# The odd folds of a transform moved from VectorE to GpSimd, in a kernel of a 2-D transform and two expert layers

**Profile.** The page is one execution under the profiler, slowest core; times in us unless marked ns, Lnnn a source line. Parts: engine busy times, 40 slices in busy tenths (PEclk is TensorE's granted clock), DMA queues, the critical chain, the costliest instruction groups (busy, mean ns, idle before and its releaser), DMA issues.

```text
span 1354.1 us, 30708 instructions
## 1 busy us (share of the span) xinstructions
PE 1277.1 (94%) x10392; PEld 1175.9 (87%) x10393; DVE 761.8 (56%) x2029; ACT 324.8 (24%) x787; POOL 520.2 (38%) x531
## 2 busy tenths in 40 slices
PE   8998999579999999999999997999999999999996
PEld 5666888558879888889999996999999999999996
DVE  6935888878585678775443544433333334333332
ACT  1013010122322323333232331222222222222221
POOL 0000011226465656555657541612443252544411
PEclk9999555579999999999999998999999999999998
DMA  7717241022212121212222221221232121232110
GB/s 322 269 62 264 91 141 64 1 76 70 83 54 87 58 83 59 75 63 87 61 84 77 68 86 43 87 68 40 78 107 74 43 90 52 77 107 75 47 39 20
DMA packets 63129, 115.98 MB, mean 86 GB/s; under 512 B 7736, under 2 KB 45377, under 8 KB 62912
## 3 DMA queue, kind: packets, MB, share of 16 engines
q1 hardware_dynamic: 39264, 72.16, 15.5%
q0 software_dynamic: 11808, 31.03, 7.0%
q10 hardware_dynamic: 11968, 11.63, 3.2%
HBM read 81.64 MB, written 34.45 MB: 86 GB/s over the span
## 4 chain that ended last, share of the span: by engine, by line
PE 74%; DVE 11%; issue 2%; DMA 1%; ACT 1%; POOL 0%; ACTq 0%; DVEq 0%; POOLq 0%; SPq 0%
PE bank L1105 22%; PE bank L1107 22%; PE bank L1106 21%; PE bank L986 3%; PE bank L969 3%; DVE hot_r L1784 2%; PE bank L1254 1%; PE bank L1117 1%; DVE hot_q L1785 1%; DVE hot_q L1783 1%; DVE hT_low L1954 1%; DVE arena L1663 1%; DVE xT_low L1947 0%; DVE arena L1728 0%; DVE arena L1657 0%
## 5 line engine op out<-in xcount | busy, mean ns | idle before, releaser
L1105 PE MATMUL bank<-weights_high,hT_high 128*128 (+1 forms) x1328 | 388.6, 293 | 0.0
L1107 PE MATMUL bank<-weights_high,hT_low 128*128 (+1 forms) x1328 | 378.4, 285 | 0.0
L1106 PE MATMUL bank<-weights_low,hT_high 128*128 (+1 forms) x1328 | 377.2, 284 | 0.0
L1105 PE MATMUL bank<-xT_high,weights_high 128*128 128x256 f32 (+2 forms) x1072 | 335.2, 313 | 9.2 <-DVE hT_low L1954 3.7
L1107 PE MATMUL bank<-xT_high,weights_low 128*128 128x256 f32 (+2 forms) x1072 | 331.1, 309 | 0.0
L1106 PE MATMUL bank<-xT_low,weights_high 128*128 128x256 f32 (+2 forms) x1072 | 330.4, 308 | 0.0
L1106 PEld LDWEIGHTS bank<-weights_low,hT_high 128*128 128x128 f32 x1328 | 250.4, 189 | 0.0
L1105 PEld LDWEIGHTS bank<-weights_high,hT_high 128*128 128x128 f32 x1328 | 250.2, 188 | 0.1
L1107 PEld LDWEIGHTS bank<-weights_high,hT_low 128*128 128x128 f32 x1328 | 250.2, 188 | 0.0
L1105 PEld LDWEIGHTS bank<-xT_high,weights_high 128*128 128x128 f32 x1072 | 204.6, 191 | 24.5 <-DVE hT_low L1954 7.8
L1107 PEld LDWEIGHTS bank<-xT_high,weights_low 128*128 128x128 f32 x1072 | 203.9, 190 | 11.3
(11 more groups left out here) (264 smaller groups left out, 1404.4 us busy)
## 6 DMA issues: line engine op xcount, KB each, us to landing
arena<-middle ACTq DMA_DIRECT2D x44, 258.0 KB
spectrum<-arena SPq DMA_DIRECT2D x39, 256.0 KB, 2.2
arena<-in_w2a_t SPq DMA_DIRECT2D x8, 1024.0 KB, 4.8
raw<-in_w1a SPq DMA_DIRECT2D x8, 1024.0 KB
raw<-in_w2a SPq DMA_DIRECT2D x8, 1024.0 KB
raw<-in_w1b SPq DMA_DIRECT2D x8, 1024.0 KB
raw<-in_w2b SPq DMA_DIRECT2D x8, 1024.0 KB
arena<-in_x SPq DMA_DIRECT2D x4, 768.0 KB, 4.4
```

The lines of the kernel that those rows point to most:

```text
L1105: pe.matmul(out_, a[0], b[0], start=start, stop=False)
L1106: pe.matmul(out_, a[0], b[1], start=False, stop=False)
L1107: return pe.matmul(out_, a[1], b[0], start=False, stop=stop)
```

**Old kernel.**

| | before |
|---|---|
| time, median of 3 runs | 1356.13 us (1355.83 to 1356.26) |
| profiled execution, its own time | 1355.83 us |
| its span in the trace | 1354.1 us |
| TensorE (PE) busy | 1277.1 us, 94% |
| VectorE (DVE) busy | 761.8 us, 56% |
| ScalarE (ACT) busy | 324.8 us, 24% |
| GpSimd (POOL) busy | 520.2 us, 38% |

**Reference program.**

```python
X = np.fft.fft(x, axis=1)
X = np.fft.fft(X, axis=2)
x = X.real.astype(np.float32)            # (4, 2496, 256) -> 9984 tokens of 256
...
logits = x @ w_gate                      # layer 1: greedy by logit, cap = N // E tokens each
h = np.maximum(x[mask] @ w1[e], 0.0)
out[mask] = h @ w2[e]
...
e_idx = np.argmax(logits, axis=1)        # layer 2: best expert, scaled by gate and sigmoid
out[mask] = gate_w[mask, None] * eom[mask, e, None] * (np.maximum(x[mask] @ w1[e], 0.0) @ w2[e])
```

**Change tried.** The subtractions that make the odd operands are taken out of VectorE's program and put at the head of GpSimd's, one pair for each load in order of the loads; the first waits for the first even fold. VectorE's even folds move one unit earlier in its order (`FOLDS_AT`; ScalarE's edge copies follow the same table). The dummy matmuls at the start go from 24 to 30.

```diff
-SPIN_START, SPIN_LISTS, SPIN_TURN, SPIN_TABLES, SPIN_BRANCH = 24, 12, 2, 24, 4
+SPIN_START, SPIN_LISTS, SPIN_TURN, SPIN_TABLES, SPIN_BRANCH = 30, 12, 2, 24, 4
...
-        FOLDS_AT = {2: (2,), 3: (3,), 5: (4,), 6: (5,), 8: (6,), 9: (7,)}
-        ODD_AT = {0: (1,), 3: (2,), 4: (3,), 6: (4,), 7: (5,), 8: (6,), 9: (7,)}
+        FOLDS_AT = {1: (2,), 2: (3,), 4: (4,), 5: (5,), 7: (6,), 8: (7,)}
...
         @block.gpsimd
         def _(pool):
+            for n, (b, h) in enumerate(loads):
+                u = n % 2
+                c0, c1 = PARTS[h]
+                w = c1 - c0
+                pool.wait_ge(s_mir[u], 16 * (n // 2 + 1))
+                pool.wait_ge(s_low[u], 16 * (n // 2 + 1))
+                if n == 0:
+                    pool.wait_ge(s_even, 1)
+                if n:
+                    pool.wait_ge(s_odd, n)
+                pool.tensor_tensor(fdif[:, 0:w], xlow[:, u, 0:w], xmir[:, u, 0:w],
+                                   ALU.subtract).then_inc(s_g2, 1)
+                pool.wait_ge(s_g2, n + 1)
+                if n == 0:
+                    pool.memset(odd[:, :, :, 0], 0.0)
+                o = odd[:, b, c0:c1]
+                pool.tensor_tensor(o[:, :, 1:P], fdif[:, 0:w, 1:P], fdif[:, 0:w, D - 1:P:-1],
+                                   ALU.subtract).then_inc(s_odd, 1)
...
             pool.wait_ge(s_even, 2 * B)
-            pool.wait_ge(s_odd, 2 * B)
...
-            def odd_fold(n):
-
-                b, h = loads[n]
-                u = n % 2
-                c0, c1 = PARTS[h]
-                w = c1 - c0
-                if n:
-                    dve.wait_ge(s_odd, n)
-                dve.tensor_tensor(fdif[:, 0:w], xlow[:, u, 0:w], xmir[:, u, 0:w], ALU.subtract).then_inc(s_g2, 1)
-                dve.wait_ge(s_g2, n + 1)
-                o = odd[:, b, c0:c1]
-                dve.tensor_tensor(o[:, :, 1:P], fdif[:, 0:w, 1:P], fdif[:, 0:w, D - 1:P:-1],
-                                  ALU.subtract).then_inc(s_odd, 1)
...
-            dve.memset(odd[:, :, :, 0], 0.0)
             for n in range(2):
                 fold(n)
-            odd_fold(0)
             for n in range(NU):
                 joined(n)
                 for m in FOLDS_AT.get(n, ()):
                     fold(m)
-                for m in ODD_AT.get(n, ()):
-                    odd_fold(m)
```

**Effect.** Run time went up by 0.52%.

| | before | after |
|---|---|---|
| time, median | 1356.13 us (5 runs, 1355.06 to 1356.37) | 1362.31 us (5 runs, 1362.03 to 1365.91) |
| ratio | | 1.0052, 95% interval 1.0039 to 1.0065 |
| profiled execution, its own time | 1355.83 us | 1359.75 us |
| its span | 1354.1 us | 1358.0 us |
| first feature matmul (end of the transform stage) | 90.25 us | 95.59 us |

The kernel became 0.5% slower. The ratio is an estimate from the runs taken together, and so is not quite the quotient of the two medians (1.0046 here). The profiled execution is the quickest of its kernel: it lost 3.9 us where the medians differ by 6.2, but it still shows where the time of the transform stage goes.

What follows compares the result with a forecast made beforehand. The prediction took TensorE to bound the transform stage, the first 90 us, with VectorE nearly full. Removing about 0.8 us of waits, with the dummy matmuls costing nothing, gave 1356.1 - 0.8 = 1355.3 us, range 1353.7 to 1357.0.

Steps and rivals of the forecast that it cites:

- VectorE loses about 20 us of work, so even folds come earlier: Transform stage: with odd folds moved to GpSimd, VectorE's even folds come earlier and most of TensorE's 0.3 + 0.38 + 0.28 us waits goes.
- the term of -0.8 us: Transform stage: the only gain in the sum, about 0.8 us of TensorE's waits for even folds removed from 1356.1 us.
- a free engine: GpSimd in the transform stage: all eight odd folds come to 8 x 5.2 = 42 us, assuming the engine is free.
- the tail: Strongest way to slower, transform stage: TensorE waits some 3 us more, 1359 us; slower by over 0.2% had chance 0.09.
- The 0.8 us of waits that would go: Transform stage: most of TensorE's 0.3 + 0.38 + 0.28 us of waits for even folds goes, about 0.8 us.
- GpSimd's cost, 2.5 ns a column, 42 us in all: Odd folds on GpSimd: 3.8 + 1.9 us expected from 1.26 us for 512 columns; all eight 8 x 5.2 = 42 us.
- The six added dummy matmuls cost nothing: Kernel start: they take 1.5 us, but the first real matmuls still end by 14.7 us, before the fold at 14.79 us.
- VectorE now sits waiting for the third input before it joins: Transform stage: VectorE waits for the third input before joining the preceding unit's finished sums; part of the 1359 us case.
- the way to slower: Transform stage: VectorE's wait for the third input plus both engines slowing each other on the same memory; 3 us more, 1359 us.
- The stages behind are the same: After the transform stage: later stages start 0.8 us earlier and are otherwise the same.

**Why the prediction was wrong.**

It said 1355.3 us, within 1353.7 to 1357.0; measured were 1362.31 us, 0.5% slower than before (ratio 1.0052, 1.0039 to 1.0065).

The main cause: VectorE's even folds read two operands from SBUF, and such an instruction does not run while GpSimd executes a subtraction that reads SBUF. The even folds, which stayed on VectorE, went from 20.0 to 40.7 us in all. What counted were the third and fourth, between 26 and 38 us: held up three times, by 6.5 us together, the fourth ended 5.7 us late, TensorE waited for it, and the transform stage ended 5.3 us later (95.59 for 90.25 us). With GpSimd writing zeros in place of its subtractions it ended at 89.53 us. And in the kernel before, with nothing else changed, idle GpSimd given subtractions of a spare tensor made the time 0.64% longer (1.0064, 1.0045 to 1.0083), given fills of that tensor not measurably (0.9998, 0.9988 to 1.0008). Late odd operands and late reloads are no cause in the changed kernel: both waits of TensorE in it (2.86 and 2.52 us) ended with an even fold, and the third input had landed by 26.00 us, as before (26.05).

The Trainium skill states this in "SBUF — State Buffer", section "Who interferes with whom": an instruction of VectorE with two SBUF inputs contends with one of GpSimd that reads SBUF, not with one that only writes. The same page of the Trainium skill, in section "SBUF: two separate sides", says that whichever starts first has the shared ports for the whole instruction and the other "fully blocks". The runs agree: an even fold of usually 0.95 us lasted 4.06 us and ended 0.8 us behind the GpSimd instruction that it met, a GpSimd instruction of usually 3.43 us that VectorE had forestalled lasted 5.00 us, and beside the fills the even folds kept 1.76, 1.49, 0.95 and 0.82 us. That it is the read and not the subtraction as such is the Trainium skill's statement; no run here parts the two.

Point by point:

- *"VectorE loses about 20 us of work, so even folds come earlier", and with it the term of -0.8 us.* This is the step that failed. VectorE lost 20.0 us of odd folds and gained 20.7 us in the even ones, by waiting; the fourth even fold came 5.7 us later, not earlier. The prediction took GpSimd as "a free engine", priced an instruction by its length alone, and put it only into the tail that the two engines slow each other: 3 us more, 1359 us, with a chance of 0.09 for anything slower by over 0.2%. That was what happened, at 5.3 us at the end of the stage.
- *The 0.8 us of waits that would go.* Near the mark once the contention is gone, with GpSimd filling in place of subtracting: 90.25 - 89.53 = 0.7 us. But this is one execution of each, and kernels in which nothing should move the stage ended it at 89.86 and 90.39 us, so the gain is not shown.
- *GpSimd's cost, 2.5 ns a column, 42 us in all.* A little high for undisturbed instructions: 3.43 us for 1536 columns, 2.2 ns a column, 9.64 us a sequence or 38.6 us. Its first odd fold was ready at 16.3 us where 15.4 was forecast, the second at 21.3 where 20.5 was, and TensorE waited for neither. In the changed kernel it was busy 15.7 + 14.0 + 11.6 + 8.9 = 50.2 us with its own waits for VectorE. The Trainium skill has 4497 ns for an add of 2048 columns ("GPSIMD Engine Reference", section "Elementwise — side-by-side cycle accounting"), 2.2 ns a column, which agrees.
- *The six added dummy matmuls cost nothing.* Right: added to the kernel before, and nothing else, they made 0.9996 (0.9986 to 1.0005).
- *"VectorE now sits waiting for the third input before it joins"* (the other half of the way to slower). This happened for only 0.87 us and TensorE did not wait for it. The wait of 2.52 us was for the even fold of the fourth load, behind two GpSimd instructions.
- *The stages behind are the same.* Right as to their work; in the profiled execution the delay of 5.3 us at the end of the stage had become 3.9 us at the end of the span. TensorE's clock, which fell to 1.2 GHz from about 17.3 to 20.7 us, cost nothing there, since TensorE waited for the fourth even fold afterwards all the same. What makes the 6.2 us between the medians out of this stays open. The clock may have a part: of the changed kernel's runs the slowest, 1365.91 us, has the lowest mean granted clock, 0.929, and the quickest, 1359.75 us, the highest, 0.935.

Why keeping the two engines apart did not help: the odd folds take 9.6 us a sequence on GpSimd and took 5.0 us on VectorE, and while they run the even folds can't. So work that took VectorE 10.0 us a sequence takes 14.6 us as turns of the two engines, by an estimate from their undisturbed lengths. With GpSimd held back so that the first four even folds kept their length, its work met later folds and the time was 0.65% above before (1.0065, 1.0049 to 1.0082).

**What to carry to other kernels.**

Before work moves from VectorE to GpSimd, look at where the operands of both lie. If the instructions that stay on VectorE read two operands from SBUF and the moved ones read SBUF, the engines take turns: add their times up as on one engine, with GpSimd's slower rate for the moved part, and then look at which of the stretched instructions the busiest engine waits for. Here 20.7 us of stretching cost 5.3 us, through two of the eight even folds. Joins with one operand in PSUM kept their 0.47 us beside GpSimd, and so did folds beside a GpSimd that only fills, so those are what can run together. A cheap test is to let the idle engine do the same kind of work on a spare tensor that nobody waits for, once reading and once only writing.

**What the runs showed of the hardware.**

- The exclusion is by instruction, and either engine can be the one that waits. In the changed kernel VectorE's instruction at 26.00 us, started first, kept its usual 1.76 us, and GpSimd's beside it ended 3.3 us later; GpSimd's at 39.87 us kept its 3.43 us, and VectorE's beside it ended 1.6 us later: each about its own usual length (3.43 and 1.76 us) behind the other. Cut into pieces of at most 448 columns (about 1.1 us each, an estimate from the lengths of 635 to 1536 columns), GpSimd's subtractions stretched an even fold of 762 columns to a mean of 1.20 us, not 2.48 us as in the changed kernel, and all 32 folds of that kernel from 40.0 to 51.8 us. That VectorE gets in between the pieces is the reading of it; the two kernels differ in their order of folds as well.
- GpSimd's fill of 1536 columns took 1.38 us, its subtraction 3.43 us; only the second disturbed VectorE.
- A wait of TensorE of 2.86 us, from 14.14 to 17.00 us, was followed by a fall of its clock from 2.4 to 1.2 GHz for about 3.4 us; a wait of 1.60 us at the same place was not, and neither was the wait of 2.52 us before 38.36 us (clock 1.00 in 38 to 44 us). With GpSimd's start put off to the second even fold, a wait of 3.00 us before 38.63 us was followed by a fall (0.59 and 0.56 in 38 to 40 and 40 to 42 us).
